# Attention ahead of two feed-forward layers: adding transfers, GpSimd's token sums, fp32r transposes, and the product with V a step later

### What is the reference?

```
k_p = k.reshape(B, H, Sp, 8, D).mean(axis=3); v_p likewise     # B 4, H 8, S 576, D 64
attn = softmax(q @ k_p^T / sqrt(D))                            # 72 pooled keys a head
x = (attn @ v_p) as [2304, 512]
x = x / sqrt(mean(x*x) + 1e-6) * rms_g
x = (silu(x @ w_gate) * (x @ w_val)) @ w_out                   # 512 -> 1536 -> 512
h = x @ w2_in; out = (h * silu-gate(h)) @ w2_out               # 512 -> 2048 -> 512
```

### Which lines change?

Six things change. For batches 2 and 3, SyncE loads the first half of each pooled row only, and GpSimd issues a transfer that adds the second half to it in SBUF, in place of its pair sums. The four token sums of the first pair go from VectorE to GpSimd. All transposes but the warming ones read their data and the identity as fp32r. The product with V comes a step later, with two buffers for the turned probabilities, and the turning of the rows too. GpSimd's mean square stands at the end of its iteration, with the first weight sums earlier. Fifteen more warming transposes are put near the start.

```
-        if 0 <= s - 4 < NT - 3:
-            order.append(("x", s - 4))
+        if 0 <= s - 5 < NT - 5:
+            order.append(("x", s - 5))
...
-        if 0 <= s - 1 < NT:
-            order.append(("pv", s - 1))
+        if 0 <= s - 2 < NT - 2:
+            order.append(("pv", s - 2))
+        if s >= NT - 1:
+            order += [("x", s - 4), ("pv", s - 1)]
...
+                n = POOL * D if b < 2 else POOL * D // 2
+                sp.dma_start(dst[:, c0:RC - 1, 0:n],
+                             rows_v[b, c0 * P:full, 0:n].rearrange("(c p) x -> p c x", p=P)).then_inc(done, 16)
+                sp.dma_start(dst[0:LAST, RC - 1, 0:n], rows_v[b, full:R, 0:n]).then_inc(done, 16)
...
-                if n in (11, 12):
-                    load_raw(made_at["r", n - 11])
+                if n == 5:
+                    load_raw(made_at["r", 0])
+                if n == 12:
+                    load_raw(made_at["r", 1])
...
+            def add_second_half(b, kind):
+                loaded(b, kind)
+                rows_v, t, n, full = (k_rows, v_rows)[kind], KV[b % 2][kind], POOL * D // 2, (RC - 1) * P
+                pool.dma_start(t[:, 0:RC - 1, 0:n], rows_v[b, 0:full, n:2 * n].rearrange("(c p) x -> p c x", p=P),
+                               accum_op=ALU.add).then_inc(s_added[kind], 16)
+                pool.dma_start(t[0:LAST, RC - 1, 0:n], rows_v[b, full:R, n:2 * n],
+                               accum_op=ALU.add).then_inc(s_added[kind], 16)
+            def token_sum(i):
+                b11, b12, b21, b22 = forms(0, 0, 0), forms(0, 0, 1), forms(0, 1, 0), forms(0, 1, 1)
+                t1, t2, t3, t4 = [xt[XHOME[0]][:, f, :, :] for f in range(4)]
+                out, one, other = ((t1, b12, b11), (t2, b22, t1), (t3, b22, b12), (t4, b21, t2))[i]
+                if i == 0:
+                    pool.wait_ge(s_xc, PT)
+                else:
+                    pool.wait_ge(s_xt, i)
+                pool.tensor_tensor(out, one, other, ALU.subtract).then_inc(s_xt, 1)
...
             for n in range(2, NT):
-                mean_square(n)
                 for b in (2, 3):
                     for kind in (0, 1):
-                        if n == 4 * b - 6 + 2 * kind:
-                            loaded(b, kind)
-                            pool_pairs(b, kind, 0, 2)
-                            pool_pairs(b, kind, 2, 4)
-                            step(pool_pairs(b, kind, 4, RC))
-                        if n == 4 * b - 5 + 2 * kind:
+                        if n == 4 * b - 4 + 2 * kind:
+                            pool.wait_ge(s_added[kind], 32 * (b - 1))
                             pool_rest(b, kind)
-                if n == 5:
+                for b in (2, 3):
+                    for kind in (0, 1):
+                        if n == 4 * b - 5 + kind:
+                            add_second_half(b, kind)
+                if n in (3, 5):
+                    weight_sums(0, ((n - 3) // 2,))
+                if n == 7:
                     value_blocks(2)
+                if n == 9:
+                    token_sum(0)
+                    token_sum(1)
                 if n == 10:
+                    token_sum(2)
+                if n == 11:
+                    token_sum(3)
                     value_blocks(3)
-                    weight_sums(0, (0,))
-                if n == 11:
-                    weight_sums(0, (1,))
...
+                mean_square(n)
...
-                    if n >= 1:
-                        act.wait_ge(s_o, n)
-                    act.activation(prT[:, :, :], prT_ps, ACT.Copy).then_inc(s_pTc, 1)
+                    if n >= 2:
+                        act.wait_ge(s_o, n - 1)
+                    act.activation(prT[n % 2][:, :, :], prT_ps, ACT.Copy).then_inc(s_pTc, 1)
...
-                    if 5 <= n < 9:
-                        token_part(0, n - 5)
...
+            def turned(block_t, block):
+                return pe.transpose(block_t.bitcast(F32R), block, ident_r[:, :])
+            def warm(count):
+                for _ in range(count):
+                    pe.transpose(ps[:, 7, 0:P], ident[:, :], ident[:, :])
...
-                    last = pe.transpose(prT_ps[:, c, :], pr[:, n % 2, c * P:(c + 1) * P], ident[:, :])
+                    last = turned(prT_ps[:, c, :], pr_words[:, n % 2, c * P:(c + 1) * P])
...
-                                prT[:, c, r0:r0 + m],
+                                prT[n % 2][:, c, r0:r0 + m],
...
+                    if n == 1:
+                        warm(10)
...
+                    if n == 0:
+                        warm(5)
```

More of the change, by code:

```diff
@@ L57, in ffn_kernel @@
     order = [("q", 0)]
-    for s in range(NT + 2):
+    for s in range(NT + 1):
         if s == 0:
@@ L62, in ffn_kernel @@
             order.append(("scores", s))
-        if 0 <= s - 1 < NT:
+        if s >= 1:
             order.append(("prT", s - 1))
@@ L385, in ffn_kernel @@
         ident = at(spot, "ident", [P, P])
+        ident_r = at(spot + 4 * P + 448, "ident_r", [P, P], F32R)
         vmask = at(spot + 4 * P, "vmask", [P, RC, HS])
@@ L399, in ffn_kernel @@
         pr = at(ah_at, "pr", [P, 2, RC * P])
-        prT = at(ah_at + 8 * RC * P, "prT", [P, RC, P])
+        prT = [at(a, f"prT{i}", [P, RC, P]) for i, a in enumerate((ah_at + 8 * RC * P, o_at[0]))]
         xs = [at(a, f"xs{i}", [P, DM]) for i, a in
@@ L406, in ffn_kernel @@
         qs = at(v_at, "qs", [P, 2, H, D])
+        qs_words = at(v_at, "qs_words", [P, 2, H, D], F32R)
+        ktwice_words = at(q_at + 8 * RC * D, "ktwice_words", [P, RC, 2, D], F32R)
+        pr_words = at(ah_at, "pr_words", [P, 2, RC * P], F32R)
+        xs_words = [at(a, f"xs_words{i}", [P, DM], F32R) for i, a in
+                    enumerate((ah_at + 12 * RC * P, ah_at + 12 * RC * P + 4 * DM, v_at + 8 * DM))]
         sq = at(x_at[1] + 4 * 4 * RC * POOL * D, "sq", [P, DM])
@@ L485, in ffn_kernel @@
         s_const, s_mask, s_ident = sem("const_made"), sem("mask_made"), sem("ident_made")
+        s_identr = sem("rounded_ident_made")
         s_pad0, s_pad, s_clear = sem("k0_pad_cleared"), sem("pad_cleared"), sem("kT_pr_cleared")
@@ L495, in ffn_kernel @@
         s_ksum, s_vsum, s_tree = sem("k_summed"), sem("v_summed"), sem("tree_level_made")
+        s_added = [sem(f"{x}_second_halves_added") for x in "kv"]
         s_vb, s_vbfront = sem("v_blocks_made"), sem("v0_front_blocks_made")
@@ L549, in load_kv @@
                     load_q(1)
-                sp.dma_start(dst[:, c0:RC - 1, :],
-                             rows_v[b, c0 * P:full, :].rearrange("(c p) x -> p c x", p=P)).then_inc(done, 16)
-                sp.dma_start(dst[0:LAST, RC - 1, :], rows_v[b, full:R, :]).then_inc(done, 16)
+                n = POOL * D if b < 2 else POOL * D // 2
+                sp.dma_start(dst[:, c0:RC - 1, 0:n],
+                             rows_v[b, c0 * P:full, 0:n].rearrange("(c p) x -> p c x", p=P)).then_inc(done, 16)
+                sp.dma_start(dst[0:LAST, RC - 1, 0:n], rows_v[b, full:R, 0:n]).then_inc(done, 16)
             def load_q(n):
@@ L1163, in token_high @@
                 else:
-                    act.wait_ge(s_xt, 4 * b + (1, 3, 2, 4)[f - 3])
+                    act.wait_ge(s_xt, 4 * b + ((1, 3, 2, 4) if b else (1, 2, 3, 4))[f - 3])
                     src = xt[XHOME[b]][:, f - 3, :, :]
@@ L1402, in keys @@
                 last.then_inc(s_kTc, 1)
+            act.wait_ge(s_ident, 1)
+            act.activation(ident_r[:, :], ident[:, :], ACT.Copy).then_inc(s_identr, 1)
             for i, lo in ((1, 0), (2, KPARTS[2][0])):
@@ L1560, in token_part @@
                     dve.wait_ge(s_xhi, form_count(b, f))
+                    if b == 0 and f >= 3:
+                        dve.wait_ge(s_xt, 4)
                     dve.tensor_tensor(xl[XHOME[b]][:, f, :, :], (b11, b21, b22, t1, t2, t3, t4)[f],
@@ L1894, in transpose_k @@
                         pe.wait_ge(s_ksum, b + 1)
-                    last = pe.transpose(flat[:, c * P:(c + 1) * P],
-                                        ktwice[:, c, :, :].rearrange("p e d -> p (e d)"), ident[:, :])
+                    last = turned(flat[:, c * P:(c + 1) * P], ktwice_words[:, c, :, :].rearrange("p e d -> p (e d)"))
                 last.then_inc(s_kTm, 1)
@@ L1902, in transpose_q @@
                     pe.wait_ge(s_qTc, n)
+                else:
+                    pe.wait_ge(s_identr, 1)
                 for c in range(KC):
-                    last = pe.transpose(q_ps[:, c, :], qs[:, n % 2, 2 * c:2 * c + 2, :].rearrange("p h d -> p (h d)"),
-                                        ident[:, :])
+                    last = turned(q_ps[:, c, :], qs_words[:, n % 2, 2 * c:2 * c + 2, :].rearrange("p h d -> p (h d)"))
                 last.then_inc(s_qTm, 1)
@@ L1960, in transpose_x @@
                 for c in range(KC):
-                    last = pe.transpose(x_ps[:, c, :], xs[n % 3][:, c * P:(c + 1) * P], ident[:, :])
```

(4 more changed lines are left out.)

### What does the profiler show before the change?

How to read it: one execution, slowest core, us unless ns; L and a number is a source line. 1 busy time by engine, 2 the same in 40 slices (tenths; PEclk the granted TensorE clock), 3 DMA queues, 4 the chain that set the end, 5 groups by cost and what they waited for, 6 DMA issues and landing times.

```text
span 855.9 us, 14078 instructions
## 1 busy us (share of the span) xinstructions
PE 847.4 (99%) x5292; PEld 831.0 (97%) x5292; DVE 553.8 (65%) x835; ACT 360.1 (42%) x640; POOL 421.6 (49%) x415
## 2 busy tenths in 40 slices
PE   7999999999999999999999999999999999999998
PEld 7999999999999999999899899999999999999998
DVE  6789757876546579965654345569634798335873
ACT  4689745543221325555553222225333534134521
POOL 6898999883428480577673044280261700004300
PEclk9999999999999999999999999999999999999999
DMA  9971578778969987565779489997689748687762
GB/s 266 280 203 40 222 265 320 269 309 303 353 215 406 412 330 273 188 265 221 280 299 370 156 301 366 373 402 254 258 310 352 247 188 289 249 333 248 256 238 108
DMA packets 95203, 235.79 MB, mean 275 GB/s; under 512 B 23072, under 2 KB 69920, under 8 KB 83616
## 3 DMA queue, kind: packets, MB, share of 16 engines
q1 hardware_dynamic: 95136, 234.90, 75.7%
HBM read 164.10 MB, written 70.78 MB: 274 GB/s over the span
## 4 chain that ended last, share of the span: by engine, by line
PE 98%; DMA 1%; DVE 0%; ACT 0%; SPq 0%; issue 0%
PE ps L2028 17%; PE ps L2027 17%; PE ps L2026 17%; PE ps L2164 5%; PE ps L2163 5%; PE ps L2162 5%; PE ps L1948 4%; PE ps L2124 3%; PE ps L2123 3%; PE ps L2122 3%; PE ps L2093 3%; PE ps L2094 3%; PE ps L2092 3%; PE ps L1917 2%; PE ps L2068 2%; PE ps L2067 2%
## 5 line engine op out<-in xcount | busy, mean ns | idle before, releaser
L2026 PE MATMUL ps<-xh,wr 128*128 128x384 f32 x840 | 281.2, 335 | 0.0
L2028 PE MATMUL ps<-xh,wr 128*128 128x384 f32 x840 | 280.8, 334 | 0.0
L2027 PE MATMUL ps<-xl,wr 128*128 128x384 f32 x840 | 280.7, 334 | 0.0
L2027 PEld LDWEIGHTS ps<-xl,wr 128*128 128x128 f32 x840 | 157.7, 188 | 0.3
L2026 PEld LDWEIGHTS ps<-xh,wr 128*128 128x128 f32 x840 | 157.7, 188 | 0.3
L2028 PEld LDWEIGHTS ps<-xh,wr 128*128 128x128 f32 x840 | 157.6, 188 | 0.0
L2163 PE MATMUL ps<-ew,efh 128*128 128x256 f32 x336 | 95.1, 283 | 0.0
L2164 PE MATMUL ps<-ew,efl 128*128 128x256 f32 x336 | 95.1, 283 | 0.0
L2162 PE MATMUL ps<-ew,efh 128*128 128x256 f32 x336 | 95.1, 283 | 0.0
L1606 DVE TENSOR_TENSOR qt<-ps,qt 128x384 f32<-128x384 f32 x84 | 46.3, 556 | 49.4 <-PE ps L2028 49.4
L964 POOL TENSOR_TENSOR eh<-eh 128x768 f32<-128x768 f32 x8 | 17.2, 2170 | 122.8 <-DVE efl L1683 122.8
(11 more groups left out here) (198 smaller groups left out, 1770.3 us busy)
## 6 DMA issues: line engine op xcount, KB each, us to landing
wr<-ring_home SPq DMA_DIRECT2D x40, 1792.0 KB, 9.8
ring_home<-wr SPq DMA_DIRECT2D x20, 1792.0 KB, 8.0
ew<-ending_home SPq DMA_DIRECT2D x8, 2048.0 KB, 8.8
out_home<-wo SPq DMA_DIRECT2D x14, 1024.0 KB, 9.4
fw<-fold_home SPq DMA_DIRECT2D x8, 1536.0 KB, 7.5
ew<-out_home SPq DMA_DIRECT2D x24, 512.0 KB, 6.9
fw<-out_home SPq DMA_DIRECT2D x18, 512.0 KB, 6.5
ending_home<-eb SPq DMA_DIRECT2D x16, 512.0 KB, 10.7
```

Of the source, the lines that this page charges most:

```text
L2026: pe.matmul(out_ps, w_hi, x_hi, start=first and c == 0, stop=False, skip_group_check=True)
L2027: pe.matmul(out_ps, w_hi, x_lo, start=False, stop=False, skip_group_check=True)
L2028: ins = pe.matmul(out_ps, w_lo, x_hi, start=False, stop=c == 1, skip_group_check=True)
```

### What were the times without the change?

| what | value |
|---|---|
| time, median of 3 runs | 857.6 us (857.34 to 858.31) |
| span of the profiled execution | 855.9 us |
| busy: PE, DVE, ACT, POOL | 99%, 65%, 42%, 49% |
| share of the chain that ended last: PE | 98% |
| DMA, whole kernel | 235.79 MB, mean 275 GB/s |
| pair sums of K and V rows on GpSimd, 512 floats, one instruction (L844) | 1,405 ns |
| token sums of the first pair on VectorE (L1549, L1551, L1554, L1557) | 1.2, 2.1, 1.4, 2.0 us |

### Faster or slower?

Change in run time: +2.4%.

The changed kernel takes 878.76 us (median of 4 runs, 877.71 to 880.24) against 857.47 us before, a ratio of 1.0242, 95% interval 1.0228 to 1.0257. It is slower by 21 us; the profiled execution's span is 876.3 us.

A forecast was written before the change was run, and what follows sets the result against it. It took TensorE's serial chain, 4.16 us a step, to bound the attention steps. Gains of 0.6 us in ten steps, 2 from the first and 2 from the last make 10, less 3 for key waits: 7 us, so 850.5 us, range 844 to 859.

The forecast's parts named there:

- GpSimd's wait for an adding transfer: Pooled keys, batches 2 and 3: GpSimd waits a step (3.5 us) after issuing; 2 us slack, 3 us charged together.
- The landing itself: Adding transfers: a 1,024 KB load of pooled rows lands after 7.6 us, half a batch's keys being about as large.
- The rival that it named: Adding transfers land at half rate, some 15 us; 18 us lost, 10 gained: 866 us; slower given 0.16.
- 0.055 to 0.06 us for a transpose of 128 columns: TensorE's attention steps: estimated fp32r transpose time, against 0.11 us each before, from a 384-column product of 0.17 us.
- 0.65 to 0.7 us saved a step: TensorE's attention steps: saving from thirteen fp32r transposes, 11.5 to 12.5 us over 18 steps, not all to be had.
- the copy of the probabilities is no longer hidden by shorter transposes: Attention steps: shorter transposes stop hiding this copy; putting the product with V a step later covers that.
- VectorE and ScalarE limit the last steps: Last attention steps: ScalarE busy 9.31, VectorE 9.56 of 10 us, so 3.5 us steps don't fit; 2 us counted.
- a gain of 2 us in the first steps: First attention steps: the later product with V leaves their serial chain; 2 us counted from these steps.

### Why was the prediction wrong?

**The main cause** is the adding transfers, with the place that waiting for them takes in GpSimd's list: the pooled keys of batches 2 and 3 are ready too late, and TensorE stands idle before them, 4.12 and 3.24 us, and then works on at half clock for some microseconds. Alone in the kernel before, the transfers make 858.5 into 874.8 us. With them undone in the changed kernel and the pair sums earlier in GpSimd's list, 878.8 becomes 866.3 us, and 865.2 with the value blocks (the pooled values laid out for TensorE) earlier too: 13.5 of 21 us.

**The prediction gave GpSimd's wait for an adding transfer about 2 us of slack and charged 1 to 2 us for each of two waits for keys, 3 us in all.** This step failed. It looked at how the wait delays the row norms, and gave the keys no deadline of their own. In the kernel before, the keys of batch 2 were ready 5.7 us ahead of TensorE. In the changed one GpSimd starts on them at 44.45 us instead of 34.0, and the start alone is then later than the lead. With the transfers alone in the kernel before it starts only 4.4 us later, but the sum can begin 9.8 us after the first issue, where the pair sums took 3.2, and TensorE stands 3.87 us. From the scores of one tile to those of the next, TensorE's delay against the kernel before grows from 2.5 to 9.4 us at the keys of batch 2 and from 9.6 to 13.6 at those of batch 3: 10.8 us where 3 were charged. It grows once more, from 12.4 to 16.9 us, at the values of batch 3, for which nothing was charged; there the last sum was made 6.8 us before the value blocks, and two token sums, which the change gives to GpSimd, stand between them.

The landing itself came out near its size, by luck: the prediction took 7.6 us from a plain load and called the half about as large, but that load has 1,024 KB and the half 512. Plain loads of such halves landed after 4.1 to 5.4 us in the changed kernel, the adding transfers after 5.7 to 7.5. The rival that it named, transfers that land in some 15 us, did not occur. What such a transfer replaces is 3.2 to 3.9 us of GpSimd's own pair sums, which need no lead. With the pair sums in the very places of the transfers the changed kernel took 870.3 us, so the transfer itself costs 8.5 us, and the later place 4.0. Part of the 8.5 is a stand of 3.28 us ahead of the first issue, which neither that run nor the one with the transfers alone has; what it waits for stays open. The Trainium skill, "DMA: Bandwidth & Descriptors", section "SWDGE vs HWDGE vs iDMA", says that only GpSimd can issue a transfer that accumulates; all adding transfers here are issued from GpSimd's queue, two issues of some 1.4 us for each tensor, and no run tries another engine. The same page, section "Anatomy of one DMA — SWDGE (gpsimd) path", fits 2.0 us plus the bytes over 436 GB/s, an estimate of 3.2 us for 512 KB; the adding transfers here took 5.7 to 7.5 us, beside loads on other queues, and the measurement decides.

**A wait costs more than its length.** The prediction had no term for TensorE's clock. TensorE stood from 50.55 to 54.67 us, and the granted clock was 0.50, the 1.2 GHz level, from 51 to 61 us. The keys and the step behind them took 7.01 us, from 54.67 to 61.68; at full clock 0.47 us for the keys and 3.66 for a step, so some 2.9 us were lost to the clock behind that one wait.

**The prediction took 0.055 to 0.06 us for a transpose of 128 columns and 0.65 to 0.7 us saved a step.** Mis-sized. At full clock four transposes take 0.34 us, 0.086 each, where they took 0.44, 0.109 each. The step without waits came down by 0.50 us, 4.16 to 3.66. That the copy of the probabilities is no longer hidden by shorter transposes, and that the later product with V covers it, was right: with the fp32r transposes alone a step took 3.98 us, and TensorE's weight loads waited 6.3 us in all for the copy, against 3.2 before.

**The prediction let VectorE and ScalarE limit the last steps.** Right about engines behind TensorE, but not about how many, nor where. With the fp32r transposes alone the kernel before took 859.0 us, not a microsecond less: in 50 to 60 us VectorE is busy for 9.76 us of 10, with the token sums on its list, as it was before the change. TensorE's 99% in the page before hid that another engine was as full. GpSimd was the third, 9.4 to 9.6 us of 10 in 40 to 70 us before the change, and the prediction read only 80 to 90 us, where it shows 7.85.

**The later product with V** was taken as a cover for the copy and as a gain of 2 us in the first steps. There it lost: TensorE stands 2.98 us before the scores of tile 2, up to 18.11 us, runs at half clock to about 23, and is 2.5 us late at the scores of tile 3 (0.3 and 1.4 us in the two runs that put only GpSimd's pair sums back). It also brings the row squares a step later, and GpSimd waits for the first of them before it pools the values of batch 1: its first mean square comes at 29.19 us instead of 23.84. VectorE waits for these values before the next scores' maximum, and TensorE stands 2.15 us for that in 36 to 38 us. The mean squares that stand ahead of the keys of batch 2 are late with it (the last ended at 41.17 us; with the transfers alone and the order as before, at 34.71): 7.1 of the 10.4 us by which GpSimd starts on these keys later. With GpSimd's pooling as before, undoing the order gave only 1.3 us (865.2 to 863.95), less than the spread of the runs (864.5 to 867.2).

**What stays open** is a third of the loss. With the pooling as before, 6.7 us stay. Putting the token sums back on VectorE gave nothing, the order 1.3 us, and the mean square first again, on top of the order, cost some 3. Each moved the wait elsewhere. GpSimd is busy 19.1 of 20 us in 40 to 60 us in all three, but so it was in the kernel before, where TensorE did not wait; so this alone does not explain it. In the run with pooling and order undone the roots on which ScalarE waits come behind weight sums and token sums that the change put there, and two such places hold 5.1 us. That this added work on a full list is the cause is argued from that trace, not shown. The earlier weight sums and the added warming transposes were not tried by themselves.

### What carries over to other kernels?

Work that is prepared ahead has a deadline of its own: read from the trace how long before its use it is ready, and compare that lead with how much later the change starts it, not only with how long it takes. A transfer in place of an engine's sum pays only if the engine has something else to do until it lands. Here GpSimd went on in order and waited: for four tensors it gave up some 14 us of pair sums and got some 9 us of issuing and 11 us of standing. Before an engine at 99% is made faster, look for the others that are as full in the same stretch.

### What had not been expected of the hardware

With nothing else changed, reading as fp32r made 128 by 128 transposes follow each other after 0.086 us instead of 0.109, nowhere near half. The adding transfers of 512 KB landed 5.7 to 7.5 us after their issue in the changed kernel, and up to 10.2 us in the kernel before with the transfers alone; the plain loads of the other halves took 4.1 to 5.4 us in the changed kernel.
